# Four tiles that TensorE streams begin 64 bytes later in an attention and convolution kernel

**Trace summary.** How to read it: one execution, slowest core, us unless ns; L and a number is a source line. 1 busy time by engine, 2 the same in 40 slices (tenths; PEclk the granted TensorE clock), 3 DMA queues, 4 the chain that set the end, 5 groups by cost and what they waited for, 6 DMA issues and landing times.

```text
span 1601.5 us, 37743 instructions
## 1 busy us (share of the span) xinstructions
PE 1591.9 (99%) x15608; PEld 1575.2 (98%) x15608; DVE 1389.5 (87%) x1935; ACT 1168.8 (73%) x2014; POOL 36.9 (2%) x28
## 2 busy tenths in 40 slices
PE   9999999999999999999999999999999999999998
PEld 8999999999999999999999999999999999999997
DVE  7898888899988888889998888888999888888887
ACT  8777677777777767778777677777877676677776
POOL 6200000000000000000000000000000000000000
PEclk9999999999999999999999999999999999999999
DMA  5100000111000000011200000002110000000000
GB/s 159 40 19 19 24 19 30 53 45 59 22 30 19 31 13 19 30 52 45 68 30 13 19 30 13 19 30 70 50 48 33 13 20 14 19 32 15 28 8 31
DMA packets 29770, 53.16 MB, mean 33 GB/s; under 512 B 2720, under 2 KB 19744, under 8 KB 29600
## 3 DMA queue, kind: packets, MB, share of 16 engines
q1 hardware_dynamic: 29600, 50.76, 9.9%
HBM read 37.89 MB, written 12.85 MB: 32 GB/s over the span
## 4 chain that ended last, share of the span: by engine, by line
PE 98%; ACT 1%; DVE 1%; issue 0%; DMA 0%; POOL 0%; SPq 0%; ACTq 0%
PE ps_av L439 51%; PE ps_h L461 16%; PE ps_y L485 16%; PE ps_s L378 13%; PE ps_y L521 0%; ACT attn_hi L611 0%; DMA raw<-v_all 0%; ACT attn L602 0%; PE ps_s L521 0%; PE ps_s L410 0%; PE ps_s L418 0%; PE ps_s L415 0%; POOL v_lo L926 0%; DVE v_lo L818 0%; ACT v_hi L589 0%
## 5 line engine op out<-in xcount | busy, mean ns | idle before, releaser
L602 ACT ACTIVATE attn<-ps_s 128x448 f32<-128x448 f32 (+2 forms) x666 | 326.2, 543 | 388.3 <-PE ps_s L378 388.2
L751 DVE SCALAR_TENSOR_TENSOR attn<-ps_s,attn 128x448 f32<-128x448 f32 (+2 forms) x666 | 383.8, 617 | 135.0 <-ACT attn L602 133.7
L439 PE MATMUL ps_av<-attn_hi,v_hi 64*128 64x448 f32 (+2 forms) x2744 | 468.4, 361 | 1.9 <-DVE x_sb L781 0.9
L439 PE MATMUL ps_av<-attn_lo,v_hi 64*128 64x448 f32 (+2 forms) x2744 | 466.5, 359 | 0.0
L439 PE MATMUL ps_av<-attn_hi,v_lo 64*128 64x448 f32 (+2 forms) x2744 | 465.6, 359 | 0.2
L772 DVE TENSOR_TENSOR attn_lo<-attn,attn_hi 128x896 fp32r<-128x896 f32 (+3 forms) x364 | 385.6, 1059 | 56.4 <-ACT attn_hi L611 30.9
L439 PEld LDWEIGHTS ps_av<-attn_hi,v_hi 64*128 64x128 f32 x2744 | 337.7, 184 | 5.6 <-issue 3.6
L439 PEld LDWEIGHTS ps_av<-attn_hi,v_lo 64*128 64x128 f32 x2744 | 338.3, 184 | 2.7 <-POOL v_lo L926 1.3
L439 PEld LDWEIGHTS ps_av<-attn_lo,v_hi 64*128 64x128 f32 x2744 | 337.1, 184 | 1.7 <-DVE attn_lo L772 0.3
L611 ACT ACTIVATE attn_hi<-attn 128x896 fp32r<-128x896 f32 (+3 forms) x364 | 336.8, 925 | 0.0
L378 PE MATMUL ps_s<-z_mv,z_hi 64*128 64x448 f32 (+2 forms) x1328 | 290.8, 363 | 0.5 <-DVE attn L751 0.5
(11 more groups left out here) (117 smaller groups left out, 1894.4 us busy)
## 6 DMA issues: line engine op xcount, KB each, us to landing
raw<-v_all SPq DMA_DIRECT2D x48, 256.0 KB, 2.7
u_sb<-u_win SPq DMA_DIRECT2D x24, 448.0 KB, 3.7
out<-y_sb SPq DMA_DIRECT2D x21, 448.0 KB, 2.9
z_raw<-z_win SPq DMA_DIRECT2D x24, 224.0 KB, 3.7
raw<-z_all SPq DMA_DIRECT2D x12, 256.0 KB, 3.5
raw<-w_all SPq DMA_DIRECT2D x8, 256.0 KB, 2.9
u_sb<-u_win SPq DMA_DIRECT2D x3, 512.0 KB, 3.5
out<-y_sb SPq DMA_DIRECT2D x3, 512.0 KB, 2.6
```

Of the source, the lines that this page charges most:

```text
L439: done = mm(ps_av[:, c, 0:WIDTHS[n]], v[rows, j * MODEL + c * P:j * MODEL + (c + 1) * P], a[rows, 2 * slot(n, p) + e, 0:WIDTHS[n]], start= ...
L602: act.activation(attn[:, slot(n, p), e, 0:WIDTHS[n]], scores_bank(n, p)[:, e, 0:WIDTHS[n]], ACT.Relu, scale=1.0 / SEQ / SEQ).then_inc(relu ...
L751: dve.scalar_tensor_tensor(a, scores_bank(n, p)[:, e, 0:WIDTHS[n]], 0.0, a, ALU.max, ALU.mult).then_inc(attn_ready, 1)
```

**Timings so far.**

- median of 3 runs: 1603.0 us (1602.76 to 1604.79)
- profiled execution, its own time: 1603.29 us
- its span in the trace: 1601.5 us
- TensorE busy: 1591.9 us, 99%
- DVE, ACT busy: 87%, 73%
- granted clock of TensorE: 0.999 of full speed

**Reference program.**

```python
S, D, d_qk = 3136, 256, 64                       # batch 4
scores = (1.0 / S) * np.matmul(z, z.transpose(0, 2, 1))
attn = np.maximum(scores, 0.0) ** 2
x = u * np.matmul(attn, v)
h = np.maximum(x @ w_in, 0.0)                    # 1024 wide
conv_out[s] = sum(conv_w[k] * h[s + k - 1] for k in range(3))
out = (h / (1 + np.exp(-conv_out))) @ w_out
```

**Change tried.** The four tiles of `z_mv` move 64 bytes up in each partition. Its one allocation becomes 64 bytes longer; since the next tile again starts at a multiple of 256, everything that is allocated behind it (`z_raw`, `v_hi`, and on) moves up by 256 bytes if the tiles lie one behind another, and keeps its place against the 256-byte grid. `z_hi` and `z_lo` stand ahead of it and stay. No instruction, wait or transfer is added, removed or moved on any engine: the same instructions in the same order have other addresses.

```diff
         z_hi = sb("z_hi", [P, PAIRS * P], F32R)
         z_lo = sb("z_lo", [P, PAIRS * P], F32R)
-        z_mv = sb("z_mv", [P, 2, 2, PITCH], F32R)
+        z_mv = sb("z_mv", [P, SHIFT + 4 * PITCH], F32R)[:, SHIFT:].rearrange("p (b r k) -> p b r k", b=2, r=2)
         z_raw = sb("z_raw", [P, WIDE])
```

**Outcome.** About level: a run takes 0.36% less time than it did.

The changed kernel takes **1597.21 us** (median of 7 runs, 1596.79 to 1599.01) against 1603.0 us before; the ratio is 0.9964, with a 95% interval of 0.9953 to 0.9976. That is 5.8 us, 0.36%, faster. The forecast was 1598.1 us, a gain of 4.9.

What follows compares the result with a forecast made beforehand. TensorE alone was taken to bound the kernel; gains of 4.3 us (blocks of 448), 0.5 (512) and 0.1 (256) summed to 4.9 us, from 1603.29 to 1598.4, less 0.3 for the median: 1598.1 us, range 1595.5 to 1603.2.

Steps and rivals of the forecast that it cites:

- What bounds the kernel: TensorE, busy 99% of the span: time is the number of matmul pairs by the distance between their starts.
- The loss per run of scores: Each run of three pairs of scores streaming z_mv loses 0.015 us, in the run and behind it.
- The term of 4.3 us for the blocks of 448: In blocks of 448 columns, 284 runs of scores by 0.015 us would gain 4.3 us.
- The bound of 8.2 us: High end for blocks of 448 columns: 24 blocks gain 8.2 us if all time above the regular pace goes.
- the 0.34 us per block called lost: Block of 448 columns: 56.37 us measured against 56.03 at the regular pace; 12 runs of scores explain 0.18.
- The blocks of 512: Three blocks of 512 columns: 36 runs of scores by 0.015 us gain 0.5 us, range -1.3 to +2.1.
- the slow pace: In blocks of 512 columns, pieces of 12 matmuls taking 1.40 us instead of 1.37, switching at runs of scores.
- The cover: z_mv's writers on ScalarE and DVE finish six or seven steps before their reader, so slower writes (8.7 us uncovered) stay hidden.
- The rival for no change: The scores' wait, bank switch or stationary pieces cause the loss, not z_mv's start: 1603.0 us, chance 0.17.
- The rival of half the gain: Only one of two losses, in the run of scores or behind it, goes: 2.5 us, 1600.5 us, chance 0.09.
- The slower rival: Everything behind z_mv lying 256 bytes higher slows some 6750 pairs; at 0.0015 us each 1608 us, chance 0.06.
- The loss goes with the start: Scores lose time because z_mv's stream starts on the 256-byte grid; moved 64 bytes, they cost what other pairs cost.

Runs made afterwards that it cites:

- the first experiment: Against the kernel before: z_mv starts 256 bytes later, still on the 256-byte grid, everything behind it placed as in the changed kernel; 1603.06 us, ratio 1.000.

**Why the prediction was right.**

**What bounds the kernel** held: TensorE alone. Every change of its pace came out in the time, from 0.4% faster to 1.9% slower, and no other engine hid any of it.

**The loss per run of scores** held in size. Steps are at 4.20 us, nothing is left behind the run, and a block went from 56.37 to 56.19 us, which is what the text gave. The term of 4.3 us for the blocks of 448 measures 4.3. The bound of 8.2 us above it was read wrongly: it took 0.23 us for the last scores of every block from one place, and the changed kernel, which loses nothing in its runs, takes 0.36 us there and still 56.19 for the block, so part of the 0.34 us per block called lost is no loss.

**The blocks of 512** were mis-sized. The sum took 0.5 us for 36 runs and kept -1.3 to +2.1 for whether the slow pace between them stays. It went in the stretch shown, where all pieces are at 1.37 us, and the three blocks together gained 1.2 us. That is 0.7 of the 0.9 us by which the forecast fell short. Since `z_mv` alone was moved, its start is what switched the pace; but with all moving tiles on the grid these blocks are quicker still, so why TensorE has these paces there the runs do not tell.

**The cover** held: the writers of `z_mv` show nowhere in TensorE's waits, and DVE stays at 87%.

**The rival for no change**, that the loss belongs to the scores and not to their start, is refuted by the gain itself, and by the attention tiles: put on the grid, they lose 0.0043 us per pair, while runs of scores take 0.60 us. **The rival of half the gain** fell by the rows after. **The slower rival** fell by the first experiment, 1603.06 us with the 256 bytes alone.

**The step that was right by luck** is the reason. "The loss goes with the start" of the moving stream was true only because all stationary pieces lay on the grid. With `z_hi` and `z_lo` moved along, the same start loses everything again, 1604.83 us. And that 64 bytes would do was taken from the other tiles, not understood: 32, 128 or 192 bytes gained nothing.

**The Trainium skill**, "SBUF — State Buffer", would have had 1603 us by its lines of 16 bytes (section "Specifications (TRN2)") and by its separate ports for TensorE's two operands (section "Who interferes with whom"). The measurement decides against it: starts of `z_mv` at 0 and 64 bytes are 5.8 us apart here, and with all stationary tiles at 64 bytes, moving tiles at 128 and at 64 are 36 us apart (1597.2 against 1633.62 us). The same skill says in "TensorE: Matmul & The Clock Gate", section "Part 2: What happens when you issue a matmul", that loading the next weights takes nothing from the running stream; here the pace depends on how the two lie to each other, which that sentence leaves no room for; what ties them no run shows.
